# Cumulative products of both attention halves in one pass, with the second half's turned queries and keys kept in DRAM

### What is the reference?

```python
B, H, S, D = q.shape                      # 4, 8, 768, 48
mag = np.sqrt(a_re * a_re + a_im * a_im)
scale = np.minimum(mag, 0.999) / (mag + 1e-06)
a_re_n, a_im_n = a_re * scale, a_im * scale
for t in range(S):
    ar, ai = (a_re_n[:, :, t, :, None], a_im_n[:, :, t, :, None])
    new_re = ar * S_re - ai * S_im
    new_im = ar * S_im + ai * S_re
    kv = np.einsum('bhd,bhe->bhde', k[:, :, t], v[:, :, t])
    S_re, S_im = (new_re + kv, new_im)
    y[:, :, t] = np.einsum('bhd,bhde->bhe', q[:, :, t], S_re)
...
x = _moe_ref(x=x, **moe_kwargs)           # x: y as 3072 tokens of 384
return _moe2_ref(x=x, **moe2_kwargs)
```

### What was edited?

One pass of 16 pieces makes the cumulative products of both halves. A piece is now 6 steps of each half, so a piece's tiles keep their width, and one step's product and sum are twice as wide (a 128x384 product and a 128x192 sum) and half as many. The parts of a complex number are laid out apart, and signs in the swap matrix change with it. Transposes go by three instead of four to a bank, so that a group belongs to one half: 8 copies a piece. The first half's copies go to the place of the turned queries and keys as before; the second half's go to a staging tile, and are stored to DRAM by piece. In the chunk parts SyncE fetches them back by chunk, two chunks deep, and ScalarE copies each into the place of the chunk that the first half has done with. The second half's chunk part follows the first half's directly; nothing is done ahead beside the chunks any more. The core of the diff (semaphore counts of removed loops and plain renaming left out):

```diff
-PIECE = 12
-TPB = 4
+PIECE = 6
+TPB = 3
...
-    W = PIECE * D
+    W = GROUPS * PIECE * D
...
+    staged = [t[:D2].rearrange("p (c h l) -> p c h l", c=NC, h=NH) for t in (x_place, mem("k_staged", NC * NH * PIECE))]
+    landed = [t.rearrange("p (a s h l) -> p a s h l", a=2, s=NP, h=NH)
+              for t in (A_place[:D2, 0:2 * NH * CHUNK], temps[:D2, 2 * NH * D:2 * NH * D + 2 * NH * CHUNK])]
...
-    NB = PIECE // TPB
+    NB = GROUPS * PIECE // TPB
...
-    MAG2_SLOT, NORM_SLOT, SCALE_SLOTS, NORMALISE_SLOTS = 0, 4, (6, 8, 10, 12, 14), (15, 16, 17, 19)
+    MAG2_SLOT, NORM_SLOT, SCALE_SLOTS, NORMALISE_SLOTS = 0, 1, (2, 3, 4, 5, 6), (7, 8, 8, 9)
...
+            def store(s):
+                sp.wait_ge(s_ev, 2 * NB * (s + 1))
+                for back, tile in zip((q_back, k_back), staged):
+                    sp.dma_start(back[s], tile.rearrange("p c h l -> p (c h l)")).then_inc(s_staged, 16)
+
+            def fetch(t):
+                if t >= 2:
+                    sp.wait_ge(s_placed, 2 * (t - 1) + START)
+                for back, tile in zip((q_back, k_back), landed):
+                    sp.dma_start(tile[:, t % 2].rearrange("p s h l -> p s (h l)"),
+                                 back[:, :, t * NH * PIECE:(t + 1) * NH * PIECE].rearrange("s p w -> p s w")).then_inc(s_back[t % 2], 16)
+
+            for s in range(AB):
+                load_a(s)
+            for s in range(NP):
+                load_kq(s)
+                if s + AB < NP:
+                    load_a(s + AB)
+                if s >= 2:
+                    store(s - 2)
+            store(NP - 2)
+            store(NP - 1)
+            sp.wait_ge(s_staged, 32 * NP)
+            for t in range(NC):
+                fetch(t)
...
+            def copy_transposes(s):
                 for j in range(2 * NB):
                     n = 2 * NB * s + j
+                    act.wait_ge(s_tr, n + 1 + START)
+                    l0 = j % 2 * TPB
+                    src = psT[n % 4][:D2, 0:TPB * P]
+                    if j // 2 % 2 == 0:
+                        out = (QTn if j < NB else KTn)[:, :, s * PIECE + l0:s * PIECE + l0 + TPB]
+                        nc.scalar.copy(out, src.rearrange("p (l n) -> p n l", l=TPB)).then_inc(s_ev, 1)
+                        continue
+                    if s:
+                        act.wait_ge(s_staged, 32 * s)
+                    out = staged[j // NB][:, :, :, l0:l0 + TPB]
+                    nc.scalar.copy(out, src.rearrange("p (l h c) -> p c h l", l=TPB, c=NC)).then_inc(s_ev, 1)
+
+            def place(t):
+                act.wait_ge(s_y, 2 * t + 2 + START)
+                act.wait_ge(s_back[t % 2], 32 * (t // 2 + 1))
+                for tile, to in zip(landed, (QT, KT)):
+                    nc.scalar.copy(to[:, :, t].rearrange("p h (s l) -> p h s l", s=NP),
+                                   tile[:, t % 2].rearrange("p s h l -> p h s l")).then_inc(s_placed, 1)
+
+            squares(0)
+            roots(0)
+            minus_imaginary(0)
+            squares(1)
+            for s in range(NP + 2):
+                if 1 <= s <= NP:
+                    cum_squares(s - 1)
+                    norm_recip(s - 1)
+                if s + 1 < NP:
+                    roots(s + 1)
+                if s + 2 < NP:
+                    squares(s + 2)
+                if s >= 2:
+                    copy_transposes(s - 2)
+                if s + 1 < NP:
+                    minus_imaginary(s + 1)
...
-                    if g == 0:
-                        ahead(t)
+                    if 0 <= g * NC + t - 1 < NC:
+                        place(g * NC + t - 1)
+                    if g == 0 and t == 0:
+                        act.wait_ge(s_staged, 32 * NP)
...
+            def step(s, l):
+                now = parts_of(cum[:, s % 2], -1, l, 1)
...
+                rows = [PIECE * D, 2 * GROUPS]
+                last = bass.AP(tensor=last.tensor, offset=last.offset, ap=[last.ap[0], rows, [0, 2], last.ap[-1]])
+                turns = bass.AP(tensor=at.tensor, offset=at.offset, ap=[at.ap[0], rows, [W, 2], at.ap[-1]])
+                nc.vector.tensor_tensor(product, last, turns, ALU.mult).then_inc(s_dve, 1)
                 ready = steps(1)
+                beside(s, 2 * l)
                 dve.wait_ge(s_dve, ready)
                 if l < PIECE - 1:
+                    nc.vector.tensor_tensor(now, product[:, 0:GROUPS], product[:, GROUPS:], ALU.add).then_inc(s_dve, 1)
...
+                        if not j:
+                            pe.wait_ge(s_placed, g * 2 * (t + 1) + START)
```

More of the change, by code:

```diff
@@ L39, with attention @@
 CAP = 0.4995
-def attention(nc, q, k, v, a_re, a_im, x_dram, decayed, mem, parts, psum, sem):
+def attention(nc, q, k, v, a_re, a_im, x_dram, q_back, k_back, decayed, mem, parts, psum, sem):
     B, H, S, D = q.shape
@@ L54, in attention @@
     assert NH * NC == P and D2 <= P and CHUNK <= P
-    qv, kv, arv, aiv = (t.rearrange("b h (c l) d -> (b h c) (l d)", l=CHUNK) for t in (q, k, a_re, a_im))
+    qv, kv, arv, aiv = (t.rearrange("b h (c l) d -> (b h c) (l d)", l=CHUNK).rearrange("(g p) w -> p g w", g=GROUPS)
+                        for t in (q, k, a_re, a_im))
     vv = v.rearrange("b h (c t) e -> (b h) c t e", t=CHUNK)
     xv = x_dram.rearrange("(b c t) n -> c t b n", b=B, t=CHUNK)
-    A = mem("a", 3 * AB * W).rearrange("p (a c w) -> p a c w", c=3, a=AB)
+    A_place = mem("a", 3 * AB * W)
+    A = A_place.rearrange("p (a c w) -> p a c w", c=3, a=AB)
     Q, K = (mem(n, 2 * W).rearrange("p (a w) -> p a w", a=2) for n in ("q", "k"))
-    cum = mem("cumulative", 2 * PIECE * D2).rearrange("p (a l c d) -> p a l c d", a=2, l=PIECE, c=2)
-    qs = mem("q_scaled", 2 * PIECE * D2).rearrange("p (a l c d) -> p a l c d", a=2, l=PIECE, c=2)
-    ks = mem("k_scaled", 2 * PIECE * D2).rearrange("p (a l c d) -> p a l c d", a=2, l=PIECE, c=2)
+    cum = mem("cumulative", 2 * 2 * W).rearrange("p (a c g l d) -> p a c g l d", a=2, c=2, g=GROUPS, l=PIECE)
+    qs = mem("q_scaled", 2 * 2 * W).rearrange("p (a l c d) -> p a l c d", a=2, c=2, d=D)
+    ks = mem("k_scaled", 2 * 2 * W).rearrange("p (a l c d) -> p a l c d", a=2, c=2, d=D)
     q_place, k_place = (t.rearrange("p a l c d -> p (a l c d)")[:CHUNK] for t in (qs, ks))
@@ L70, in attention @@
     sqr, sqi, m2, r0, r2, e, u, n2, w0, z = (temps[:, i * W:(i + 1) * W] for i in range(10))
-    csq = mem("cumulative_squares", PIECE * D2)
-    product = mem("step_product", 2 * D2).rearrange("p (k c d) -> p k c d", k=2, c=2)
+    csq = mem("cumulative_squares", 2 * W)
+    product = mem("step_product", 4 * GROUPS * D).rearrange("p (k c d) -> p k c d", k=2 * GROUPS, c=2)
     QT = mem("q_transposed", NH * S)[:D2].rearrange("p (h c l) -> p h c l", h=NH, c=NC)
@@ L80, in attention @@
     V, state = V_wide[:, :, 0:NH], state_wide[:, 0:NH]
-    grown, turned = (t[:D2, 0:NH * D].rearrange("p (h e) -> p h e", h=NH) for t in (mem("state_grown", NH * D), csq))
+    assert 2 * NH * D + 2 * NH * CHUNK <= 10 * W and 2 * NH * CHUNK <= 3 * AB * W
+    grown, turned = (temps[:D2, i * NH * D:(i + 1) * NH * D].rearrange("p (h e) -> p h e", h=NH) for i in range(2))
     high, low, swap = parts
@@ L137, in attention @@
     s_xs = sem("x_stored")
+    s_staged = sem("second_half_stored")
+    s_back = [sem("second_half_back_even"), sem("second_half_back_odd")]
+    s_placed = sem("second_half_placed")
     s_dve = sem("attention_dve_step")
@@ L142, in attention, with parts_of @@
     s_count = sem("under_smallest_counted")
-    DVE_STEPS = NP * (5 + 2 * PIECE - 1) + 2 * (NC - 1)
-    MAG2_SLOT, NORM_SLOT, SCALE_SLOTS, NORMALISE_SLOTS = 0, 4, (6, 8, 10, 12, 14), (15, 16, 17, 19)
+    MAG2_SLOT, NORM_SLOT, SCALE_SLOTS, NORMALISE_SLOTS = 0, 1, (2, 3, 4, 5, 6), (7, 8, 8, 9)
     NORMALISE, SCALE = len(NORMALISE_SLOTS), len(SCALE_SLOTS)
     assert max(SCALE_SLOTS + NORMALISE_SLOTS) < 2 * PIECE - 1
-    TR = 2 * NB * NP + 1
+    def parts_of(t, c, l, first):
+        at = t[:, first, 0, l] if len(t.shape) == 5 else t[:, first, l * D:(l + 1) * D]
+        return bass.AP(tensor=at.tensor, offset=at.offset, ap=[at.ap[0], [PIECE * D, GROUPS], [c * W, 2], at.ap[-1]])
     with nc.Block() as block:
@@ L190, in _, with load_a @@
         def _(sp):
[L191 to L209, removed]
+            def load_a(s):
+                if s >= AB:
+                    sp.wait_ge(s_cum, s - AB + 1 + START)
+                for c, src in enumerate((arv, aiv)):
+                    sp.dma_start(A[:, s % AB, 1 + c].rearrange("p (g w) -> p g w", g=GROUPS),
+                                 src[:, :, s * PIECE * D:(s + 1) * PIECE * D]).then_inc(s_aload[s % AB], 16)
@@ new lines, in load_kq @@
+            def load_kq(s):
+                if s >= 2:
+                    sp.wait_ge(s_kq, s - 1 + START)
+                for tile, src in ((K, kv), (Q, qv)):
+                    sp.dma_start(tile[:, s % 2].rearrange("p (g w) -> p g w", g=GROUPS),
```

(180 more changed lines are left out.)

64 lines of the change are left out of this document (17 added, 47 removed).

### What did one profiled run look like?

How to read it: one execution, slowest core, us unless ns; L and a number is a source line. 1 busy time by engine, 2 the same in 40 slices (tenths; PEclk the granted TensorE clock), 3 DMA queues, 4 the chain that set the end, 5 groups by cost and what they waited for, 6 DMA issues and landing times. The chain is left out here.

```text
span 1114.8 us, 15381 instructions
## 1 busy us (share of the span) xinstructions
PE 864.3 (78%) x5628; PEld 761.6 (68%) x5628; DVE 632.4 (57%) x1203; ACT 473.8 (43%) x828; POOL 70.5 (6%) x94
## 2 busy tenths in 40 slices
PE   0133389993233899965699997699999999999998
PEld 0122379992223899932699997588888888888887
DVE  5999946679999455405767775343333333333332
ACT  5667555436665432223356554333322332232322
POOL 1000000000000000000224232000000000000000
PEclk9966579996665899987699999699999999999999
DMA  3222032123220011165585641200101000000000
GB/s 106 85 85 65 21 96 55 44 52 100 85 64 22 19 47 44 34 233 182 199 310 200 219 164 37 85 1 1 58 1 57 0 30 28 1 29 1 29 1 29
DMA packets 43308, 81.24 MB, mean 73 GB/s; under 512 B 6979, under 2 KB 26715, under 8 KB 42977
## 3 DMA queue, kind: packets, MB, share of 16 engines
q1 hardware_dynamic: 36192, 64.71, 17.3%
q0 software_dynamic: 3712, 10.81, 3.5%
q10 hardware_dynamic: 3328, 4.72, 1.5%
HBM read 68.19 MB, written 12.91 MB: 73 GB/s over the span
## 5 line engine op out<-in xcount | busy, mean ns | idle before, releaser
L550 PE MATMUL banks<-attention 128*96 128x128 f32 x384 | 80.8, 401 | 190.4 <-ACT attention L269 133.3
L1494 PE MATMUL banks<-dense_xT,w_even 128*128 128x512 f32 x864 | 215.5, 394 | 1.4 <-DVE dense_xT L1393 1.4
L1416 DVE TENSOR_TENSOR leaky<-low,banks 128x512 f32<-128x512 f32 x96 | 66.0, 687 | 257.1 <-ACT low L1456 257.1
L1507 PE MATMUL banks<-dense_hT,w_out_split 128*128 128x512 f32 x864 | 211.7, 389 | 0.0
L550 PEld LDWEIGHTS banks<-attention 128*96 128x96 f32 x384 | 70.5, 191 | 200.2 <-ACT attention L269 141.6
L1494 PEld LDWEIGHTS banks<-dense_xT,w_even 128*128 128x128 f32 x864 | 162.7, 190 | 35.4 <-DVE dense_xT L1393 1.8
L1507 PEld LDWEIGHTS banks<-dense_hT,w_out_split 128*128 128x128 f32 x864 | 162.0, 188 | 34.6 <-DVE dense_hT L1419 0.8
L1456 ACT ACTIVATE low<-banks 128x512 f32<-128x512 f32 x96 | 57.4, 598 | 272.3 <-PE banks L1494 272.3
L601 PE MATMUL banks<-attention 96*96 96x96 f32 x512 | 85.9, 249 | 0.2
L603 PE MATMUL banks<-attention 96*96 96x96 f32 x512 | 85.2, 248 | 0.0
L436 DVE TENSOR_TENSOR attention<-attention 128x192 f32<-128x192 f32 x190 | 67.6, 356 | 4.9
(11 more groups left out here) (180 smaller groups left out, 1318.5 us busy)
## 6 DMA issues: line engine op xcount, KB each, us to landing
w_raw_even<-in_moe_w SPq DMA_DIRECT2D x8, 1536.0 KB, 6.9
w_raw_odd<-in_moe_w SPq DMA_DIRECT2D x8, 1536.0 KB, 9.7
attention<-in_a_re SPq DMA_DIRECT2D x16, 288.0 KB, 3.0
attention<-in_a_im SPq DMA_DIRECT2D x16, 288.0 KB, 3.3
attention<-in_v POOLq DMA_DIRECT2D x16, 288.0 KB, 4.8
attention<-in_k SPq DMA_DIRECT2D x16, 288.0 KB, 3.7
attention<-in_q SPq DMA_DIRECT2D x16, 288.0 KB, 4.0
x_rows<-attention ACTq DMA_DIRECT2D x16, 288.0 KB, 2.7
```

The source lines that it names most:

```text
L550: ins = nc.tensor.transpose(psT[n % 4][:D2, i * P:(i + 1) * P], tile[:, (j % NB) * TPB + i].rearrange("p c d -> p (c d)"), ident)
L1416: nc.vector.tensor_tensor(act_h[:, g % 3], low[:, g % 3], psH[g % 3], ALU.max).then_inc(s_act, 1)
L1494: ins = nc.tensor.matmul(psH[g % 3], W_in[:, a, k, f * P:(f + 1) * P], xT[:, n % 2, b, k], start=(k == 0 and (a, b) == SPLIT[0]), stop=(k ...
L1507: ins = nc.tensor.matmul(psO[m], W_out[:, a, f, m * P:(m + 1) * P], hT[:, g % HR, b], start=(f == 0 and (a, b) == SPLIT[0]), stop=(f == KF ...
```

### How long did it take before?

| | us |
|---|---|
| median of 3 runs | 1116.6 (1114.72 to 1117.56) |
| profiled execution | 1116.38 |
| its span | 1114.8 |
| busy in the span: TensorE / VectorE / ScalarE | 864.3 / 632.4 / 473.8 |

### What was expected?

VectorE was taken to set the pace until the chunk parts begin. Eight more pieces cost 114.8 us, the first eight save 15.2 and 121.3 us between the parts go: -21.7 us, so 1095 us, range 1087 to 1111.

### What happened to the run time?

New time over old: 0.984, so faster.

The changed kernel takes 1099.3 us (median; 1096.6 to 1101.6) against 1117.1 us before in the same comparison: ratio 0.984, 95% interval 0.981 to 0.988, faster by 1.2 to 1.9%. The forecast was 1095 us, range 1087 to 1111. The profiled execution (1096.6 us) has a span of 1095.0 us.

The account below looks back on a forecast made before the run.

Parts of the forecast that it names:

- this loss: Cumulative part: the 11 steps the second half took beside the first half's chunks, counted in the sum as a loss.
- The price of a step: Cumulative part, VectorE: wide sum 356 ns, wide product about 562; six steps 5.5 us instead of 7.3, a piece 14.35.
- The sum, term by term: Attention: eight more pieces cost 114.8 us, the first eight save 15.2, 121.3 between the chunk parts go: -21.7 us.
- the term that the forecast put at nothing: Between the two chunk parts: the whole 121.3 us go, with no loss counted where one part follows the other.
- The rival: Cumulative part, ScalarE: eight copies delay the negated imaginary part; 2 us more a piece make about 1122 us; slower 0.09.
- Fetching and placing: Chunk parts, ScalarE: two wide copies, about 3 us a chunk, should fit ahead of the output copies.

Follow-up runs that it names:

- the change's second profile: The changed kernel timed again, unaltered, beside the kernel before: 1099.7 us, ratio 0.985.

### Why was the prediction right, and where its sum was off?

**The main cause.** The change is faster because fewer of VectorE's operations wait for the one just before them. A cumulative product is a chain of steps, a product and a sum each, in which each operation waits for the one before it. With the two halves in one pass the chain has half as many links, and the two halves' work in a link is independent. With the change's pass kept, but each step cut into two half-wide operations that wait for each other, the kernel took 1134.4 us, slower than before (1116.1); with that one wait in each pair gone, and not an operation more or less, 1109.5 us: 24.9 us for the waits. A piece (a sixteenth of the pass, six steps of each half) takes 16.26 us with these waits and 14.77 without. Joining the two operations into one of double width, as the change does, gave about 10 us more: 1099.3 to 1099.7 us, with pieces of 13.96 us.

**The one pass itself loses.** One pass looks like a gain, since there is one tail instead of two. The kernel with one pass whose half-wide operations wait for each other shows that it costs 18 us when the steps stay as they were (1134.4 against 1116.1 us): its pieces take 16.26 us, where the kernel before has 16.25. Its first scores come at 283.4 us. Before, the two cumulative stretches on the path added up to 152.2 + 121.2 = 273.4 us: until the first half's scores, and from the end of its last chunk to the second half's scores at 374.05. In the rows of the kernel before, the last two matmuls of that chunk start at 252.68 us, 0.085 us apart, so the next could have started at 252.85.

```profile
152.20 0.89 PE L569 MATMUL banks<-attention 96*96 96x96 f32 x8 [0.82 <-ACT attention L311]
...
252.68 0.33 PE L603 MATMUL banks<-attention 96*96 96x96 f32 x2
260.98 3.64 PE L550 MATMUL banks<-attention 128*96 128x128 f32 x16 [7.97 <-DVE attention L405]
```

So 10 us are lost ahead of the chunks, where the second half's first 11 steps and preparations used to be hidden beside the first half's chunks. Taking that overlap from the kernel before cost it 13.6 us, 5.1 of them one wait that the edit itself made, so the size fits. The forecast had this loss in its sum. The remaining 7 us are lost in the chunk parts: TensorE is idle for 2.06 us between the first half's and the second half's, and some score matmuls run at the lower clock (mean granted clock 0.94, 0.92 and 0.95 in three windows of 28 us, 1.00 in the others).

**The price of a step.** The forecast priced the wide product and sum at 562 and 356 ns by the slope of the narrow ones; they are 555 and 354 ns. It took 1.9 us off a piece, 1.8 by these sums and 0.1 for idle time; the measured saving is 16.25 - 13.96 = 2.29 us. The kernel with each step as two independent half-wide operations splits it: 1.48 us from the missing waits (16.25 to 14.77), 0.81 us from the width (14.77 to 13.96). The forecast's sum of profiled durations for a piece's steps, 7.3 us before against 5.5, comes near this for a wrong reason, and so in part by luck: it puts all of the saving down to the width. By that count, half-wide operations side by side would have had no gain, and they have most of it.

The Trainium skill, page "Perfetto Trace Analysis", section "Optimizing Scalar/DVE Operations", gives each operation a fixed overhead as engine-busy time, and says that the profiled latency is about twice this, since the write-acknowledgement half overlaps with the next instruction, and that grouping operations can help. The trace agrees with the overlap: two independent products whose mean is 0.349 us took 0.62 us together, and 0.74 with a wait between them. The Trainium skill, page "VectorE: DVE Perf Modes", section "The DRAIN you can't avoid", reports copies in a row that took the same time with and without a semaphore after each; here, with short operations, the wait cost 0.12 us in each pair, and the measurement decides.

**The sum, term by term.** Forecast: first scores at 152.2 us as before, plus 114.8 us for eight more pieces, less 15.2 us that the first eight save, so 251.8 us; then the 121.3 us between the two chunk parts go, with everything else as before: 21.7 us less. Measured: first scores at 248.4 us, 3.4 us better. Sixteen pieces at 13.96 instead of 14.35 us would have made it 6.2 us; 2.8 us of that were lost outside the full pieces (22.2 us before, 25.0 now), which the forecast took as unchanged; what cost them stays open.

Against the forecast went the chunk parts, which the sum took to follow each other without loss: from the first half's first scores to the second's it is 102.9 us, not 100.65, and the second part takes 102.9 us to its last output copy, not 101.3. That is 3.8 us, the term that the forecast put at nothing. It is the turn of TensorE's loop over the halves, and the lower clock at which some matmuls run behind it: with that loop written out the two stretches take 100.5 and 101.1 us, and the kernel took 1092.8 us, 6.9 us less than the change run beside it. The kernel before has the same loop; by its rows above, TensorE waits 7.97 us for VectorE where the loop turns, so the turn should have cost nothing there; no run tested this.

The two misses, 3.4 and 3.8 us, nearly cancel, so that 21.2 us earlier at the end of attention comes so close to the forecast's 21.7 is partly luck. The profiled execution is the fastest of the change's four and lost 1.4 us again behind attention; the medians differ by 16 to 18 us, and executions of the change differ by 5 us among each other. Where that difference lies isn't settled; the change's second profile shows some slow score matmuls at the first half's start instead of at the seam.

**The rival.** The forecast's way to slower was ScalarE: eight copies of turned (transposed) queries and keys a piece stand ahead of the negated imaginary part that the next piece's first product waits for, with 0.3 us to spare; had they cost 2 us more a piece, it was to take 1122 us (1095 + 16 x 1.7). It was close. The copies cost 538 and 563 ns each, and the negation started at 124.73 us, right behind the last two of them (1.21 us from 123.54) and just after VectorE had normalised (1.35 us from 123.34). It ended at 125.42, and the next piece's first product started at 125.59, behind the last sum that ended at 125.56. So there was 0.14 us to spare, less than counted, and it was enough: VectorE was busy 27.8 of 28 us, ScalarE 24.9.

**Fetching and placing.** Fetching the second half's queries and keys from DRAM and copying them into place was forecast as free, and is free by the trace: a chunk takes 13.02 us with it and without, with ScalarE at 15.0 of 28 us and the DMA share at 0.64.

### What carries over to other kernels?

Where a recurrence bounds an engine, look for a second, independent recurrence before widening anything: put side by side, its operations fill the time in which the first one's are waited for, and here joining the two into one instruction was the smaller part of the gain. When two parts that were apart are put next to each other, look at what the gap between them had hidden: here overlapped work worth some 8 to 13 us, and the turn of a loop that lay in idle time before. A sum of profiled durations counts as busy what the next independent operation can use, so take the time from start to start, with and without a wait.

### What did the runs show of the hardware?

- VectorE: two independent 128x192 products in a row take 0.62 us, 0.74 to 0.75 us with a wait of the second for the first; two 128x96 sums 0.42 to 0.43 us against 0.54 to 0.55. The mean of one in the profile hardly moves (349 and 355 ns; 250 and 255 ns).
- TensorE: at the turn of its loop over the halves it stood idle for 2.06 to 2.48 us in five profiles of kernels with one pass, and not at all with the loop written out. The Trainium skill, page "Runtime: NRT & Kernel Launch", section "Instruction fetch mechanics", says that instructions are fetched ahead in sequence only, which fits; no run here shows the fetch itself.
- The granted clock: TensorE ran some of the first score matmuls of a part at 1.49 to 1.59 us for eight instead of 0.84 to 0.91, with a mean clock of 0.94 in the window of the seam, so partly at the lower of its two levels (1.2 GHz). Before it TensorE had stood for some 2 us, or worked with long idle times. In one profile this came at the seam, in another of the same kernel at the first half's start, where 2.42 us idle at the seam had no slow matmuls behind them.
